# Reordering the split work of the expert tiles in a fused RWKV, dense MLP and mixture-of-experts kernel

## What was changed

The order in which DVE and ACT do the pieces of their work is rearranged in the early tiles and in the half tiles. In the routing of the last block, DVE does a piece of hidden values (`hidden_lows(tile, 3)`) once the one-hot choice is written, and GpSimd no longer makes a third of the second tile's low weights. TensorE does half of a down projection between the ranks and the turning of the next rows. The four portions of the plan are spread differently: two stand between pieces of hidden values in the second early tile, two behind them, between pieces of the next tile's weights. ACT scales the output rows instead of DVE; DVE only writes their indices (`set_index`), ahead of the next tile's rows. SC gets a second buffer. The rows of the first late tile are issued ahead of its weights.

```diff
--- before.py
+++ after.py
...
     S1 = place(e_, "S1", [P, 2])
-    SC = place(e_, "SC", [P, 2])
+    SC = place(e_, "SC", [P, 2, 2])
     IDF = place(e_, "IDF", [P, 2])
...
         scale_ready = sem("scale_ready")
+        index_ready = sem("index_ready")
         out_written = sem("out_written")
...
 
-            def load_tile(tile, row, e):
+            def load_tile(tile, row, e, rows_first=False):
+                if rows_first:
+                    sp.wait_ge(scale_ready, tile.n - 1)
+                    sp.nop(nofuse=True)
+                    sp.wait_ge(x_turned, tile.two_before)
+                    sp.nop(nofuse=True)
+                    load_rows(tile, row)
                 sp.wait_ge(w1_low, 3 * tile.n - 3)
...
                 load_w2(e, tile.buffer)
-                sp.wait_ge(scale_ready, tile.n - 1)
-                sp.nop(nofuse=True)
-                sp.wait_ge(x_turned, tile.two_before)
-                sp.nop(nofuse=True)
-                load_rows(tile, row)
+                if not rows_first:
+                    sp.wait_ge(scale_ready, tile.n - 1)
+                    sp.nop(nofuse=True)
+                    sp.wait_ge(x_turned, tile.two_before)
+                    sp.nop(nofuse=True)
+                    load_rows(tile, row)
 
...
             sp.nop(nofuse=True)
-            with sp.Fori(0, LATE_HALVES) as i:
+            for place_, tile in enumerate(late_tiles(0)):
+                load_tile(tile, late_row(place_), late_expert(place_), place_ == 0)
+            with sp.Fori(1, LATE_HALVES) as i:
                 for place_, tile in enumerate(late_tiles(i)):
...
             send_records(CH - 2)
-
-            tile = EARLY_TILES[1]
-            pool.wait_ge(w1_high, 3 * tile.n + 2)
-            pool.wait_ge(w1_low, 3 * tile.n)
-            cut = slice(EF, 2 * EF)
-            nc.gpsimd.tensor_tensor(W1L[1][:, cut], W1[1][:, cut], W1H[1][:, cut], ALU.subtract).then_inc(w1_low, 1)
 
...
 
+            def scale_rows(tile):
+                act.wait_ge(index_ready, tile.n + 1)
+                for half in tile.halves:
+                    act.wait_ge(yo_ready, tile.before + half + 1)
+                    nc.scalar.activation(YO[:, half, :], YO_PS[half][:, 0:DM], ACT.Copy,
+                                         scale=SC[:, tile.buffer, half:half + 1]).then_inc(yo_scaled, 1)
+
             def expert_tile(tile, next_tile):
                 exps(tile)
+                early = isinstance(tile.n, int) and tile.n < EARLY
                 if tile.half_tile:
+                    w1_highs(next_tile, (0,))
                     right_halves(tile, 0)
+                    w1_highs(next_tile, (1,))
+                    hidden_highs(tile, 0)
                     right_halves(tile, 1)
-                for f in range(ET // 2):
-                    hidden_highs(tile, f)
-                    if tile.half_tile and f < 2:
-                        right_halves(tile, f + 2)
-                    if next_tile and f < KT:
-                        w1_highs(next_tile, range(f, f + 1))
+                    hidden_highs(tile, 1)
+                    right_halves(tile, 2)
+                    w1_highs(next_tile, (2,))
+                    hidden_highs(tile, 2)
+                    right_halves(tile, 3)
+                    hidden_highs(tile, 3)
+                elif early and tile.n == EARLY - 1:
+                    for f in range(ET // 2):
+                        hidden_highs(tile, f)
+                    w1_highs(next_tile)
+                else:
+                    for f in range(ET // 2):
+                        if next_tile and f < KT and not early:
+                            w1_highs(next_tile, (f,))
+                        hidden_highs(tile, f)
+                        if next_tile and f < KT and early:
+                            w1_highs(next_tile, (f,))
                 if next_tile:
...
                     w2_highs(next_tile, 1)
+                scale_rows(tile)
 
...
             hidden_highs(tile, 2)
+            w1_highs(following, (0,))
             hidden_highs(tile, 3)
-            w1_highs(following)
+            w1_highs(following, (1,))
+            w1_highs(following, (2,))
             exps(tile)
...
             w2_highs(following, 1)
+            scale_rows(tile)
             expert_tile(EARLY_TILES[1], EARLY_TILES[2])
...
 
-            def route(n):
+            def route(n, meanwhile=None):
                 dve.wait_ge(logits_turned, n)
...
                 tt(RC[:, :, R_SH:R_SH + NE], L, MX[:, :].unsqueeze(2).broadcast_to(wide), ALU.subtract)
+                if meanwhile:
+                    meanwhile()
                 dve.wait_ge(onehot_ready, n)
...
                 g.step(tt(SM[:, rows_], SM[:, rows_], S1[:, rows_], ALU.mult))
-                g.step(nc.vector.reciprocal(SC[:, rows_], SM[:, rows_]))
+                g.step(nc.vector.reciprocal(SC[:, tile.buffer, rows_], SM[:, rows_]))
                 assert g.k == 4
...
 
-            def scale_rows(tile):
+            def set_index(tile):
                 need(dve, out_written, 16 * tile.before)
...
                 rows_ = slice(0, len(tile.halves))
-                nc.vector.tensor_copy(IDX[:, rows_], IDF[:, rows_])
-                for half in tile.halves:
-                    dve.wait_ge(yo_ready, tile.before + half + 1)
-                    nc.vector.tensor_scalar(YO[:, half, :], YO_PS[half][:, 0:DM], SC[:, half:half + 1], None, ALU.mult)\
-                      .then_inc(yo_scaled, 1)
+                nc.vector.tensor_copy(IDX[:, rows_], IDF[:, rows_]).then_inc(index_ready, 1)
 
...
                     sum_halves(tile, 0)
+                    w1_lows(next_tile, (0,))
+                    hidden_lows(tile, 0)
                     sum_halves(tile, 1)
-                for f in range(ET // 2):
-                    hidden_lows(tile, f)
-                    if tile.half_tile and f < 2:
-                        sum_halves(tile, f + 2)
-                    if next_tile and f < KT:
-                        w1_lows(next_tile, range(f, f + 1))
-                    if isinstance(tile.n, int) and tile.n == 1:
-                        (plan_counts, plan_kinds, plan_entries, plan_rows)[f](plan)
+                    hidden_lows(tile, 1)
+                    sum_halves(tile, 2)
+                    w1_lows(next_tile, (1,))
+                    hidden_lows(tile, 2)
+                    sum_halves(tile, 3)
+                    hidden_lows(tile, 3)
+                    w1_lows(next_tile, (2,))
+                elif isinstance(tile.n, int) and tile.n == EARLY - 1:
+                    for f in range(ET // 2):
+                        hidden_lows(tile, f)
+                    w1_lows(next_tile)
+                else:
+                    for f in range(ET // 2):
+                        if next_tile and f < KT:
+                            w1_lows(next_tile, (f,))
+                        hidden_lows(tile, f)
+                set_index(tile)
                 if next_tile:
...
                     w2_lows(next_tile, 1)
-                scale_rows(tile)
 
...
             copy_logits(CH)
-            hidden_lows(tile, 3)
             w1_lows(following, (0,))
-            route(CH)
+            route(CH, lambda: hidden_lows(tile, 3))
+            w1_lows(following, (1,))
             copy_ranks(CH)
+            positions(CH)
+            nc.vector.tensor_copy(BASEI[:, :], BASE[:, :]).then_inc(base_ready, 1)
             w1_lows(following, (2,))
...
             gates(tile)
-            positions(CH)
-            nc.vector.tensor_copy(BASEI[:, :], BASE[:, :]).then_inc(base_ready, 1)
+            set_index(tile)
             w2_lows(following, 0)
-            w2_lows(following, 1)
-            scale_rows(tile)
 
...
             plan = Chain(setup, c.at + c.k)
-            expert_tile(EARLY_TILES[1], EARLY_TILES[2])
+            tile, following = EARLY_TILES[1], EARLY_TILES[2]
+            gates(tile)
+            hidden_lows(tile, 0)
+            plan_counts(plan)
+            hidden_lows(tile, 1)
+            plan_kinds(plan)
+            hidden_lows(tile, 2)
+            w2_lows(tile, 1)
+            hidden_lows(tile, 3)
+            set_index(tile)
+            plan_entries(plan)
+            w1_lows(following, (0,))
+            x_lows(following)
+            w1_lows(following, (1, 2))
+            plan_rows(plan)
+            w2_lows(following, 0)
+            w2_lows(following, 1)
             expert_tile(EARLY_TILES[2], late_tiles(0)[0])
...
 
-            def expert_down(tile, halves=None):
+            def expert_down(tile, halves=None, fs=range(ET)):
                 wh, wl = W2H[tile.buffer], W2L[tile.buffer]
-                need(pe, yo_scaled, tile.before)
+                if fs[0] == 0:
+                    need(pe, yo_scaled, tile.before)
                 for half in halves or tile.halves:
                     tk = slice(P * half, P * half + P)
-                    for f in range(ET):
+                    for f in fs:
```

(6 more changed lines are left out.)

## The program it belongs to

```python
for t in range(S):
    cur = np.einsum('bhd,bhe->bhde', u[None] * kt, vt)
    y[:, :, t] = np.einsum('bhd,bhde->bhe', rt, state + cur)
    state = w[None, :, :, None] * state + np.einsum('bhd,bhe->bhde', kt, vt)
...
x = silu(x @ w_gate) * (x @ w_val) @ w_out            # 384 -> 1536 -> 384
...
e_idx = np.argmax(x @ w_gate2, axis=1)
gate_w = probs[np.arange(N), e_idx]
eom = 1.0 / (1.0 + np.exp(-(x @ w_output_gate)))
for e in range(8):
    mask = e_idx == e
    ye = np.maximum(x[mask] @ w1[e], 0.0) @ w2[e]      # 384 -> 1024 -> 384
    out[mask] = gate_w[mask, None] * eom[mask, e, None] * ye
```

## The kernel as it stood

| What | Value |
|---|---|
| Median of three runs | 900.76 us |
| The profiled execution, its own time | 899.33 us |
| Its span | 897.5 us |
| PE busy | 857.3 us (96%) |
| DVE busy | 587.0 us (65%) |
| ACT busy | 300.4 us (33%) |
| Mean granted clock | 0.989 |
| DVE's compare at L1034 in the last routing, beside GpSimd's L663 of 2.45 us | 1.89 us |
| One row scaling on DVE (L1250, 128x384) | 0.61 us |

### Its profile

How to read it: one execution, slowest core, us unless ns; L and a number is a source line. 1 busy time by engine, 2 the same in 40 slices (tenths; PEclk the granted TensorE clock), 3 DMA queues, 4 the chain that set the end, 5 groups by cost and what they waited for, 6 DMA issues and landing times.

```text
span 897.5 us, 15594 instructions
## 1 busy us (share of the span) xinstructions
PE 857.3 (96%) x5725; PEld 760.6 (85%) x5725; DVE 587.0 (65%) x1075; ACT 300.4 (33%) x472; POOL 173.9 (19%) x146
## 2 busy tenths in 40 slices
PE   5699999999999999999999999998899999999996
PEld 4688888888888888888888888888899999999995
DVE  8778756675567546634543455569769777987781
ACT  1233223111311131113112312444337565665550
POOL 4923302332132312230101000013010101000110
PEclk9999999999999999999999999999899999999998
DMA  9843420242024202420010005156876668667700
GB/s 378 282 156 131 153 81 22 81 159 64 0 83 147 92 1 64 133 95 0 11 45 37 0 10 199 76 211 216 355 272 234 243 231 313 244 232 249 274 16 18
DMA packets 35935, 125.79 MB, mean 140 GB/s; under 512 B 4044, under 2 KB 19328, under 8 KB 30256
## 3 DMA queue, kind: packets, MB, share of 16 engines
q1 hardware_dynamic: 31504, 108.20, 34.7%
q0 software_dynamic: 3520, 9.87, 2.8%
q10 hardware_dynamic: 864, 7.08, 2.2%
HBM read 107.32 MB, written 18.88 MB: 141 GB/s over the span
## 4 chain that ended last, share of the span: by engine, by line
PE 85%; DVE 7%; issue 3%; DMA 2%; ACT 1%; SPq 0%; DVEq 0%; POOL 0%; ACTq 0%; POOLq 0%
PE bank L1472 33%; PE bank L1516 6%; PE bank L1518 6%; PE bank L1517 6%; PE bank L1566 4%; PE bank L1568 3%; PE bank L1567 3%; PE bank L1548 3%; PE bank L1549 3%; PE bank L1550 3%; PE bank L1397 3%; PE bank L1417 2%; PE bank L1545 2%; PE bank L1382 2%; PE bank L1409 2%
## 5 line engine op out<-in xcount | busy, mean ns | idle before, releaser
L1472 PE MATMUL bank<-X1H,WH 128*128 128x512 f32 x432 | 169.5, 392 | 4.2 <-DVE X1L L1010 4.2
L1472 PE MATMUL bank<-X1L,WH 128*128 128x512 f32 x432 | 168.8, 391 | 0.0
L1472 PE MATMUL bank<-X1H,WL 128*128 128x512 f32 x432 | 168.8, 391 | 0.0
L1154 DVE TENSOR_TENSOR TT<-bank,SG 128x512 f32<-128x512 f32 x72 | 49.7, 690 | 120.7 <-ACT SG L760 120.2
L760 ACT ACTIVATE SG<-bank 128x512 f32<-128x512 f32 x72 | 43.0, 598 | 234.8 <-PE bank L1472 234.8
L690 ACT ACTIVATE AH<-PP 128x512 fp32r<-128x512 f32 (+1 forms) x78 | 46.1, 598 | 162.2 <-DVE PP L1159 162.2
L1472 PEld LDWEIGHTS bank<-X1H,WH 128*128 128x128 f32 x432 | 81.4, 188 | 21.1 <-issue 4.3
L1162 DVE TENSOR_TENSOR AL<-PP,AH 128x512 fp32r<-128x512 f32 (+1 forms) x78 | 63.3, 817 | 50.9 <-ACT AH L690 50.9
L1472 PEld LDWEIGHTS bank<-X1H,WL 128*128 128x128 f32 x432 | 81.5, 189 | 17.1
L1472 PEld LDWEIGHTS bank<-X1L,WH 128*128 128x128 f32 x432 | 81.6, 189 | 16.6
L1516 PE MATMUL bank<-AH,WH 128*128 128x512 f32 (+1 forms) x234 | 91.0, 389 | 0.0
(11 more groups left out here) (226 smaller groups left out, 1860.0 us busy)
## 6 DMA issues: line engine op xcount, KB each, us to landing
W_EVEN<-w SPq DMA_DIRECT2D x20, 1536.0 KB, 9.2
W_ODD<-w SPq DMA_DIRECT2D x18, 1536.0 KB, 9.1
RK_IN<-unit_rk SPq DMA_DIRECT2D x18, 736.0 KB, 4.6
V_IN<-unit_v SPq DMA_DIRECT2D x18, 448.0 KB, 3.9
STG<-w_dense ACTq DMA_DIRECT2D x6, 1152.0 KB, 5.5
X<-mixed SPq DMA_DIRECT2D x6, 768.0 KB, 4.4
mixed<-YS SPq DMA_DIRECT2D x40, 96.0 KB, 2.1
XG_ODD<-store SPq DMA_DIRECT2D x9, 394.0 KB, 8.4
```

The lines of the kernel that those rows point to most:

```text
L1154: tt(TT[:, :], GATE_PS[:, :], SG[:, :], ALU.mult).then_inc(gate_free, 1)
L1472: last = mm(bank_[:, :], lhs[:, f, m, k * P:k * P + P], rhs[:, k, :], start=(x == 0), stop=(x == len(terms) - 1))
```

## Forecast, written ahead of the run

TensorE, busy 96% of the span, was taken as the bound. 13.0 us of waits, less 0.8 and 1.7 kept, plus 3.9 of clock, gave 14.4 us: 900.8 becomes about 886 us, likely 880 to 893.

## Timing with the edit

New time over old: 0.9852, so faster.

The changed kernel takes 887.15 us (median of four runs, 886.67 to 889.18) against 900.42 us before (median with a fourth run of that kernel; 897.71 to 903.96): a ratio of 0.9852, 95% interval 0.9819 to 0.9885, so 13.3 us less. The profiled execution took 887.55 us and its span is 885.7 us, 11.8 us under the span before.

The account below looks back on a forecast made before the run.

Parts of the forecast that it names:

- The last HL: In half tiles: forecast to come some 2 us sooner, by a count of DVE and ACT work.
- 4.8 us of waits for HL: TensorE's waits for HL in seven half tiles, counted as won except for 1.7 us.
- 1.7 us of them: Half tiles: waiting counted as kept, as set_index ahead of x_lows waits for the previous tile's scatter, landing in 6.4 us.
- the gap ahead of the ranks: TensorE's 1.6 us wait ahead of the ranks, forecast to go through faster routing and half a down projection put between.
- the gap for HL: Second early tile: 3.2 us forecast gone, as HL no longer stands behind the plan's last steps.
- the gap for the first late rows: First late tile: 3.4 us wait for its rows, about 0.8 expected to stay with rows ahead of 3 MB of weights.
- 3.9 us of clock: Lower granted clock after three early gaps, costing up to 1.5, 1.7 and 0.7 us; all counted as won.
- the step by which the index copy waits for the previous tile's output scatter: Half tiles: strongest way to end slower, x_lows held over 2.4 us in each of seven, 17 us, for 903 us.
- Routing in the first tile: Route stops waiting for GpSimd's neighbour, beside which its compare took 1.89 us; part of removing the 1.6 us ranks gap.
- Scaling on ACT: Row scaling forecast to move 0.6 us per half off DVE, which isn't on the path.
- 13.0 us of waits: Sum of four causes of TensorE waits from 585 us on: 4.8, 3.4, 3.2 and 1.6 us.

## Afterwards

### Why the prediction was right in its total and wrong in its terms

The forecast was 886 us, from 900.8 us less 14.4 us; measured were 887.15 us, 13.3 us less. The total was right by luck, as two misses of opposite sign partly cancelled: by the traces, laid over each other from the start of the first tile's down projection, the half tiles gave 4.8 us more than counted and the early tiles 7.7 us less.

- **The main cause.** The new order inside the half tiles is the largest part of the gain. With the old order put back in the seven half tiles alone, the kernel took 896.8 us in place of 887.2 us. With only the new order put into the kernel before, it took 890.9 us, 0.9875 of the 902.2 us that the kernel before took beside it. In the trace the stretch with the half tiles is 7.9 us of 11.6 us. DVE used to do all three W1L pieces of the next tile (low parts of its first weights), 1.2 us each, between the first and the last HL (low parts of hidden values, which TensorE's down projection waits for) of a half tile; now one is done ahead of the first HL, while there is time, and one behind the last. The last HL ends 8.3 us after the start of the half tile's up projection in place of 10.6 us.
- **Half tiles: the mechanism was right, a size was off.** The last HL came 2.3 us sooner, where some 2 were forecast. The forecast counted 4.8 us of waits for HL, kept 1.7 us of them for the index copy that now stands ahead of XL (the low parts of the next rows), and so won 3.1 us; the stretch measured 7.9 us. The mis-sized term is the 4.8 us. A half tile's row turn and down projection took 6.34 us in the old order and 4.86 us with the new order alone, 1.48 us less, where the list of waits names 0.68. A matmul is shown for 0.34 us where the next could start after 0.17, so a short stop shows as no idle time. Over seven half tiles the order is worth 10.4 us. The 1.7 us kept were near in size but not in cause. In the changed kernel the same stage takes 5.10 us, 5.45 in the first half tile, 2.1 us more in all than with the order alone. The index takes 0.06 us of each, and only in the first does DVE wait for a scatter ahead of it. About 0.19 us of each is ACT's row scaling, which starts this tile's first copy 0.2 us later; with the scaling back on DVE that copy is early again. Pair tiles' up projections became 0.4 us longer in all, which leaves the 7.9.
- **Early tiles: the scatter was seen in the wrong place.** The forecast had the gap ahead of the ranks (1.6 us), the gap for HL (3.2), most of the gap for the first late rows (2.6) and 3.9 us of clock come back, 11.3 us in all; 3.6 us came. All the old gaps did go. But the step by which the index copy waits for the previous tile's output scatter looked only at half tiles. In the second early tile that scatter leaves late, because GpSimd first waits until its scatters of the last block's tokens into the store have landed: DVE waited 7.7 us with the third tile's weights behind it, TensorE stood still for 7.6 us and then ran at 0.50 of the clock for five microseconds. With the index written behind the plan, and nothing else moved, the kernel took 880.8 us. So 6.4 us of the early tiles' gain were given back here.
- **Routing in the first tile: right.** DVE's compare fell from 1.89 to 0.19 us once GpSimd's 2.45 us subtraction was gone from beside it, the logits were copied 2.6 us sooner from that common point, and the second early tile started 3.7 us sooner. With the first tile's old orders put back, GpSimd's subtraction among them, the compare was 1.89 us again and the kernel took 892.1 us (902.2 us before, beside it). The Trainium skill, on the page "SBUF — State Buffer", section "SBUF: two separate sides", says that a DVE operation with two SBUF inputs and a GpSimd operation that reads SBUF lock each other out of one port pair for a whole instruction. The trace agrees: the compare started 0.6 us into GpSimd's subtraction in all three traces that have it, and ended within 0.1 us of its end.
- **The rows of the first late tile: the cure was right, the distance wrong.** The forecast kept 0.8 of 3.4 us; none stayed. It had the plan end as long before its rows are needed as before. The plan ended 5.5 us later from the common point, at 633.3 us, and TensorE wants the rows at 640.9 us, 7.6 us behind it where it was 11.8 us. Issued ahead of the weights the rows landed in 3.3 us. With only that load put back behind them they took 10.1 us, TensorE waited 5.0 us and the kernel took 894.7 us.
- **Scaling on ACT: right in time.** It moved 15 us of work off DVE, and with the scaling back on DVE the kernel took 887.2 us, the same. It was not free: it is the 0.19 us in each half tile, which about equals what DVE's scaling costs in other stages.
- **The clock.** The forecast had it fall after no gap. It fell after the new one: at 0.50 and 0.93 in the two stretches behind it, 2.5 and 0.35 us, about 2.9 us lost. The 3.9 us that were to come back were counted too low themselves. The slow clock behind the wait for the first late rows was priced at 0.7 us by one stretch at 0.86, but it began in the stretch ahead of it, at 0.80. The row turn and down projection there took 10.54 us, where the same work took 9.01 us at full clock near the end, so 1.5 us. The forecast's 13.0 us of waits also left out 0.5 us for the copy of the ranks.

### What to carry to other kernels

In an in-order engine, a write that has to wait for a DMA of the previous tile belongs behind all the work that the next tile needs, not ahead of it: here one index copy of 0.17 us held up the plan and 3.5 us of work on weights for 7.7 us. When an order puts such a write earlier, follow the DMA back to its issue, through the issuing engine's own waits, tile by tile; a median landing time says nothing of when it is issued. And take the price of a stall from the start-to-start time of the whole stage at full speed, here 6.34 against 4.86 us, as the idle time beside the waits, 0.68 us, names less than half of it.

### What was not expected of the hardware

The same kind of gap was followed by the low clock in one trace and not in another, each of one execution. In the kernel before, idle times of 0.85 and 2.40 us in the second early tile were followed by a stretch at a mean clock of 0.66. In the kernel with only the half tiles' new order, idle times of 0.75 and 2.40 us at the same place were followed by none:

```profile
625.00:630.00 5.00, 3.30 (x19) 3.30 (x20) 4.66 (x16) 0.00 (x0) 2.13 (x2) 1.00 0.24 92
630.00:635.00 5.00, 5.00 (x40) 5.00 (x39) 5.00 (x9) 0.60 (x1) 0.00 (x0) 1.00 0.41 118
```

The third early tile started 1.6 us sooner there, which the wait for the first late rows, 5.0 us in place of 3.4, then took in. So a term for the clock behind a gap of two or three microseconds, 1.7 us here, is a chance and not a price.
